# Splitting a folded weight in eight pieces, and one pair of products moved ahead of the last down product

### What does this kernel compute?

```
attn   = linear attention with complex decay        (4 x 8 heads, 768 steps, 48 columns)
x      = attn as 3072 rows of 384
expert = argmax(x @ w_gate); gate = its softmax weight     (8 experts)
x      = gate * (relu(x @ w1[expert]) @ w2[expert])        (384 -> 1024 -> 384)
a = x @ m1 ; b = x @ m2                                    (384 -> 1024 each)
out = (a * b) @ w3 @ w_out                                 (1024 -> 1024 -> 384)
```

### What was edited?

1. The folded weight is split in eight pieces of 384 columns. ACT casts piece j at item 3 + j (items 3 to 10), DVE subtracts piece j one item later (items 4 to 11), each at the end of its part of the item. `wfold_lo` now counts to 8.
2. The first group of rows of the second MLP is loaded by ACT, one DMA at the end of each of the items 14 to 17, in place of SP.
3. PE transposes the first group at the ends of items 28 (two blocks) and 29 (one block); ACT and DVE split them there.
4. The first pair of products of `both(0)` stands ahead of `down(30)`, and writes to banks 1 and 0. The second pair follows `down(30)` and writes b to bank 5, from which `copy_y(30)` reads, so it waits for that.

```
@@ constants
+        X2_ITEM = 14
+        def first_bank(n, j):
+            return 1 if (n, j) == (0, 0) else 2 + j % 2
+        def second_bank(n, j):
+            return 0 if (n, j) == (0, 0) else 4 + j % 2
@@ SP
-            sp.wait_ge(wfold_lo, 1)
-            for n in range(NB):
+            for n in range(1, NB):
@@ ACT
+            def upper_wfold(j):
+                act.wait_ge(wfold_loaded, 16)
+                nc.scalar.copy(wfold_half[0][:, j], wfold_sb[:, j]).then_inc(wfold_hi, 1)
+            def load_first_x2(t):
+                act.wait_ge(wfold_lo, NJ)
+                act.wait_ge(y_stored, 16 * ready_item(0))
+                act.dma_start(x2[:, 0, t], ys_d[t * P:(t + 1) * P, :]).then_inc(x2_loaded[0], 16)
...
-                if i == WFOLD_ITEM:
-                    act.wait_ge(wfold_loaded, 16)
-                    nc.scalar.copy(wfold_half[0], wfold_sb).then_inc(wfold_hi, 1)
+                if WFOLD_ITEM <= i < WFOLD_ITEM + NJ:
+                    upper_wfold(i - WFOLD_ITEM)
+                if X2_ITEM <= i < X2_ITEM + 4:
+                    load_first_x2(i - X2_ITEM)
+                if i == NS - 3:
+                    copy_x2(0, 0, 2)
+                if i == NS - 2:
+                    copy_x2(0, 2, KC)
             relu_h(NS - 1)
             store_rows(NS - 2)
-            copy_x2(0, 0, KC)
@@ DVE
+            def lower_wfold(j):
+                dve.wait_ge(wfold_hi, j + 1)
+                V.tensor_tensor(wfold_half[1][:, j], wfold_sb[:, j], wfold_half[0][:, j].bitcast(fp32), ALU.subtract
+                                ).then_inc(wfold_lo, 1)
...
-                if i == WFOLD_ITEM:
-                    dve.wait_ge(wfold_hi, 1)
-                    V.tensor_tensor(wfold_half[1], wfold_sb, wfold_half[0].bitcast(fp32), ALU.subtract).then_inc(wfold_lo, 1)
+                if WFOLD_ITEM < i <= WFOLD_ITEM + NJ:
+                    lower_wfold(i - WFOLD_ITEM - 1)
+                if i == NS - 3:
+                    lower_x2(0, 0, 2)
+                if i == NS - 2:
+                    lower_x2(0, 2, KC)
             copy_y(NS - 2)
-            lower_x2(0)
@@ PE
                 transpose_h(i)
+                if i == NS - 3:
+                    transpose_x2(0, 0, 2)
+                if i == NS - 2:
+                    transpose_x2(0, 2, KC)
             up(NS - 1)
             down(NS - 2)
-            transpose_x2(0, 0, KC)
             transpose_h(NS - 1)
-            down(NS - 1)
...
-                    elif j == 1:
+                    elif j == 0:
+                        pe.wait_ge(relu_done, 2 * NS)
+                        pe.wait_ge(xt_lo, NS)
+                    else:
                         pe.wait_ge(fy_copied, NS)
...
             pe.wait_ge(m_split, 4)
+            both(0, 0, 1)
+            down(NS - 1)
             for n in range(NB):
-                both(n)
+                both(n, 0 if n else 1, NJ)
```

More of the change, by code:

```diff
@@ L428, in bass_attention_moe_mlp @@
         WFOLD_ITEM = 3
+        X2_ITEM = 14
+        assert ready_item(0) < X2_ITEM and WFOLD_ITEM + NJ < X2_ITEM and X2_ITEM + 4 < NS - 3
         def x2_bank(n, kc):
             return kc % 2 if n else 6 + kc % 2
+        def first_bank(n, j):
+            return 1 if (n, j) == (0, 0) else 2 + j % 2
+        def second_bank(n, j):
+            return 0 if (n, j) == (0, 0) else 4 + j % 2
         def m3_buf(i):
@@ L1147, in copy_a_half @@
                         act.wait_ge(ab_ready, n * NJ + j - 1)
-                    nc.scalar.copy(a_sb[:, j % 2], psum[:, 2 + j % 2, :]).then_inc(a_copied, 1)
+                    nc.scalar.copy(a_sb[:, j % 2], psum[:, first_bank(n, j), :]).then_inc(a_copied, 1)
                     if j:
@@ L1572, in lower_ht, with lower_x2 @@
                     V.tensor_tensor(lo, psum[:, 3 + half, :], hi.bitcast(fp32), ALU.subtract).then_inc(ht_lo, 1)
-            def lower_x2(n):
-                for kc in range(KC):
+            def lower_wfold(j):
+                dve.wait_ge(wfold_hi, j + 1)
+                V.tensor_tensor(wfold_half[1][:, j], wfold_sb[:, j], wfold_half[0][:, j].bitcast(fp32), ALU.subtract
+                                ).then_inc(wfold_lo, 1)
+            def lower_x2(n, k0, k1):
+                for kc in range(k0, k1):
                     dve.wait_ge(x2_hi, n * KC + kc + 1)
@@ L1606, in mul_ab @@
                         dve.wait_ge(ab_lo, n * NJ + j - 1)
-                    V.tensor_tensor(ab_f[:, j % 2], psum[:, 4 + j % 2, :], a_sb[:, j % 2], ALU.mult).then_inc(ab_ready, 1)
+                    V.tensor_tensor(ab_f[:, j % 2], psum[:, second_bank(n, j), :], a_sb[:, j % 2], ALU.mult).then_inc(ab_ready, 1)
                     if j:
@@ L1614, in _ @@
                 if n < NB - 1:
-                    lower_x2(n + 1)
+                    lower_x2(n + 1, 0, KC)
         @block.tensor
@@ L1927, in _, with both @@
                 transpose_h(i)
+                if i == NS - 3:
+                    transpose_x2(0, 0, 2)
+                if i == NS - 2:
+                    transpose_x2(0, 2, KC)
             up(NS - 1)
             down(NS - 2)
-            transpose_x2(0, 0, KC)
             transpose_h(NS - 1)
-            down(NS - 1)
-            def both(n):
-                pe.wait_ge(x2_lo, KC * (n + 1))
-                for j in range(NJ):
+            def both(n, j0, j1):
+                if j0 == 0:
+                    pe.wait_ge(x2_lo, KC * (n + 1))
+                for j in range(j0, j1):
                     if n or j >= 2:
                         pe.wait_ge(ab_ready, n * NJ + j - 1)
-                    elif j == 1:
+                    elif j == 0:
+                        pe.wait_ge(relu_done, 2 * NS)
+                        pe.wait_ge(xt_lo, NS)
+                    else:
                         pe.wait_ge(fy_copied, NS)
-                    for m, bank in ((1, 4), (0, 2)):
+                    for m, bank in ((1, second_bank(n, j)), (0, first_bank(n, j))):
                         for kc in range(KC):
                             for x, y in TERMS:
-                                last = mm(psum[:, bank + j % 2, :], m_half[m][x][:, kc, j * P:(j + 1) * P], x2t[y][:, kc, :],
+                                last = mm(psum[:, bank, :], m_half[m][x][:, kc, j * P:(j + 1) * P], x2t[y][:, kc, :],
                                           start=(kc == 0 and x + y == 0), stop=(kc == KC - 1 and x == 1))
@@ L1968, in _ @@
                 if n == 0:
-                    pe.wait_ge(wfold_lo, 1)
+                    pe.wait_ge(wfold_lo, NJ)
                 project(n)
```

### What did one profiled run look like?

The page is one execution under the profiler, slowest core; times in us unless marked ns, Lnnn a source line. Parts: engine busy times, 40 slices in busy tenths (PEclk is TensorE's granted clock), DMA queues, the critical chain, the costliest instruction groups (busy, mean ns, idle before and its releaser), DMA issues.

```text
span 983.2 us, 17951 instructions
## 1 busy us (share of the span) xinstructions
PE 913.4 (93%) x6799; PEld 809.8 (82%) x6799; DVE 438.9 (45%) x705; ACT 409.6 (42%) x618; POOL 401.4 (41%) x230
## 2 busy tenths in 40 slices
PE   2789989889889999899999999999999999999996
PEld 2578888778778768798999999987888989898986
DVE  4978989889867322522222222222313131313130
ACT  5788888778663522322232222321313131312121
POOL 7647656766744347717437726700010101010101
PEclk9999999999999999999999999999999999999998
DMA  9624452552264375434253536201010102000000
GB/s 241 132 44 93 93 105 59 128 108 58 78 196 171 121 246 180 161 105 134 77 170 109 173 106 209 67 33 42 18 48 1 65 0 66 0 33 1 33 1 33
DMA packets 160151, 91.81 MB, mean 93 GB/s; under 512 B 128576, under 2 KB 152896, under 8 KB 160064
## 3 DMA queue, kind: packets, MB, share of 16 engines
q1 hardware_dynamic: 146912, 67.21, 25.5%
q10 hardware_dynamic: 10080, 13.89, 4.4%
q0 software_dynamic: 3072, 9.49, 2.5%
HBM read 71.77 MB, written 18.81 MB: 92 GB/s over the span
## 4 chain that ended last, share of the span: by engine, by line
PE 70%; DVE 14%; POOL 5%; issue 5%; ACT 4%; DMA 0%; SPq 0%; ACTq 0%; DVEq 0%; POOLq 0%
PE psum L1945 20%; PE psum L1882 13%; PE psum L1904 13%; PE psum L1957 10%; PE psum L425 6%; PE psum L1784 3%; DVE arena L1180 2%; PE psum L1717 2%; DVE arena L1258 2%; DVE arena L1209 1%; PE psum L1743 1%; POOL x_by_expert L715 1%; POOL arena L684 1%; DVE arena L1194 1%; DVE wfold_half L1592 1%
## 5 line engine op out<-in xcount | busy, mean ns | idle before, releaser
L1945 PE MATMUL psum<-x2t,ring 128*128 128x512 f32 x864 | 197.1, 389 | 0.0
L1945 PEld LDWEIGHTS psum<-x2t,ring 128*128 128x128 f32 x864 | 162.1, 188 | 33.5
L425 PE MATMUL psum<-arena 128*128 128x128 f32 x925 | 127.2, 279 | 32.0 <-DVE arena L1180 19.4
L817 POOL DMA_INDIRECT out_dram<-arena x24 | 23.1, 963 | 319.4 <-ACT arena L1158 319.4
L425 PEld LDWEIGHTS psum<-arena 128*128 128x128 f32 x925 | 107.3, 143 | 46.8 <-POOL arena L652 19.3
L1882 PE MATMUL psum<-ring,f_xt 128*128 x558 | 137.2, 400 | 4.4 <-DVE f_xt L1566 4.4
L1904 PE MATMUL psum<-ring,f_ht 128*128 x744 | 137.1, 339 | 2.0 <-DVE f_ht L1572 2.0
L1904 PEld LDWEIGHTS psum<-ring,f_ht 128*128 128x128 f32 x744 | 128.1, 188 | 2.4 <-issue 2.3
L1882 PEld LDWEIGHTS psum<-ring,f_xt 128*128 128x128 f32 x558 | 103.7, 190 | 26.0 <-issue 4.9
L1607 DVE TENSOR_TENSOR ab_f<-psum,a_sb 128x512 f32<-128x512 f32 x48 | 33.2, 692 | 204.6 <-ACT a_sb L1148 204.6
L1957 PE MATMUL psum<-wfold_half,ab 128*128 128x384 f32 x576 | 102.8, 336 | 0.0
(11 more groups left out here) (180 smaller groups left out, 1363.8 us busy)
## 6 DMA issues: line engine op xcount, KB each, us to landing
stage<-in_moe_w_dram SPq DMA_DIRECT2D x16, 1536.0 KB, 7.2
y_dense<-arena ACTq DMA_DIRECT2D x31, 194.0 KB, 2.3
arena<-x_by_expert ACTq DMA_DIRECT2D x28, 194.0 KB, 2.5
arena<-y_dense SPq DMA_DIRECT2D x24, 194.0 KB, 3.8
arena<-in_a_re_dram SPq DMA_DIRECT2D x24, 192.0 KB, 3.7
arena<-in_a_im_dram SPq DMA_DIRECT2D x24, 192.0 KB, 3.9
arena<-in_q_dram SPq DMA_DIRECT2D x24, 192.0 KB, 2.7
arena<-in_k_dram SPq DMA_DIRECT2D x24, 192.0 KB, 3.4
```

Source lines behind the costliest of these rows:

```text
L425: return nc.tensor.transpose(psum[:, bank, c0:c0 + P], src, ident)
L1945: last = mm(psum[:, bank + j % 2, :], m_half[m][x][:, kc, j * P:(j + 1) * P], x2t[y][:, kc, :], start=(kc == 0 and x + y == 0), stop=(kc = ...
```

### What were the times without the change?

| | |
|---|---|
| median of 3 runs | 989.5 us (988.66 to 989.72) |
| the profiled execution's own time | 984.87 us |
| its span, first to last instruction | 983.2 us |
| mean granted TensorE clock | 0.991 |
| PE busy | 913.4 us, 93% of the span |
| DVE, ACT, POOL busy | 438.9, 409.6, 401.4 us |

### Did it help?

The edit saved 0.55% of the run time.

The changed kernel takes 982.63 us (median of 5 runs, 982.06 to 983.98), the kernel before 988.66 us beside it (5 runs, 987.39 to 989.72): ratio 0.9945, 95% interval 0.9929 to 0.9960. The forecast was 983.5 us, by a gain of 6.0. The medians are 6.03 apart; the ratio gives a gain of 5.4 us, and its interval 4.0 to 7.0.

The account below looks back on a forecast made before the run. PE, busy 93% of the span, was taken as the bound. Split -5.37 + 2.8 = -2.6 us and turn -4.32 + 0.9 = -3.4 make -6.0: 983.5 us, 8-in-10 range 980.3 to 986.8.

Parts of the forecast that it names:

- The loss at the split, 5.37 us: `up(4)` to `up(6)`: 24.33 us in place of 18.96, by a 3.45 us wait and slow `up(5)`; all won back.
- DVE and POOL take turns for whole instructions: Folded weight's split: DVE's subtraction stands until POOL's instruction is over, so cutting in eight doesn't shorten that wait; -6.0 us.
- The rival in which pieces don't wait: Split: by sharing, or DVE first each time, pieces never wait for POOL; -8.8 us, 980.7 us; chance 0.17.
- Pieces 3, 4 and 7: 0.88, 0.55 and 0.88: After `up(8)`, `up(9)` and `up(12)`: pieces land behind POOL's subtraction, making the next `up` late by these us.
- Piece 0: too close to call, half of 0.99: After `up(5)`: 0.99 us late if POOL starts first, 0.02 or less if DVE does; 0.5 taken.
- The turn, -3.4: Turn to the second MLP: both old waits go, 4.32 us, and a new wait for `copy_y(30)` costs 0.9.
- The new gap: After `down(30)`: the second pair waits for `copy_y(30)`, 0.85 or 1.17 us by kind of start; 0.9 taken.
- The clock: PE behind new gaps: no fall counted; rival had 1.6 us each for 3 or 4 gaps, about 988.9 us, chance 0.06.
- POOL wins the handover: Rival, pieces 3 and 7: POOL's queued cast and next subtraction go first, 9.6 us more each; 993.1 or 1002.7; chance 0.09.
- The sum: Whole kernel: -2.6 us for the pieces and -3.4 for the turn make -6.0 us, 983.5 us; chance 0.62.
- The recorded bounds: Bounds given for the summed gain of -6.0 us: -5.2 and -6.7.

Follow-up runs that it names:

- e2: The changed kernel with the folded weight split in one go at item 3, as before; turn as changed: 985.67 us, ratio 0.9965.
- e3: The kernel before with the whole split of the folded weight at item 6 in place of item 3: 984.54 us, ratio 0.9960.
- e5: The changed kernel with sixteen pieces of 192 columns in place of eight of 384, first x2 loads six items later: 986.15 us, ratio 0.9969.
- e4: The changed kernel with each of DVE's eight pieces ahead of `lower_ht` in place of behind it: 980.79 us, ratio 0.9920.
- e1: The kernel before with the folded weight split in eight pieces and nothing else of the change: 988.63 us over 11 runs, ratio 0.9994.

### Why was the prediction right, by its own steps?

**The loss at the split, 5.37 us, goes whole.** Right. `up(5)` is on time and the low clock is gone, in the changed kernel and in every variant without the wait; e2 has both back. The size was 0.1 too high: the two items take 9.52 + 9.54 = 19.06 us undisturbed (e3), not 18.96, so the loss was 5.27.

**DVE and POOL take turns for whole instructions.** Right, and shown from three sides: a piece of 384 columns lasts 0.55 us alone and 7.1 to 7.2 behind a subtraction; one of half the size lasts only 0.2 us less there (e5); the subtraction of 3072 columns shrinks from 7.98 to 3.36 us by standing elsewhere (e3). The rival in which pieces don't wait is out. The rule of the Trainium skill ("SBUF — State Buffer", "Who interferes with whom"), an exclusive lock between a DVE instruction with two SBUF inputs and a GpSimd one that reads SBUF, agrees. This also narrows what was said of the engines at the start, that one waits for another only by a semaphore. The 7.18 us of a piece with 0.55 us of work are a wait for POOL with no semaphore of its own: it counts as the instruction's duration and stands in no list of waits.

**Pieces 3, 4 and 7: 0.88, 0.55 and 0.88.** Measured 0.90, 0.44 and 0.90. Piece 4 is less late because the cast was held up by 0.33 us, not 0.40, and the subtraction behind it came 12.25 us after `up(8)` (456.03 - 443.78), not 12.36.

**Piece 0: too close to call, half of 0.99.** It is 0.98 late: POOL was first, by 0.06 us (416.72 and 416.78). This is the term that was mis-sized most, a toss-up entered at half its price: 3.2 us for the pieces where 2.8 was forecast, near the upper bound of 3.3. The pieces give back 3.2 of 5.4 us, and e4 shows that all but 0.1 of it was avoidable.

**The turn, -3.4.** Measured -3.3: from the last eight transposes to the second pair were 671.85 + 4.12 - 661.28 = 14.69 us and are 674.93 - 664.86 = 10.07, less what the moved transposes cost, 10.39 - 9.52 = 0.87 and 9.98 - 9.54 = 0.44 us in their items. Those are 1.31 where 1.18 was counted. So -3.31, and -3.28 in e2. The new gap is 0.87 where 0.9 was taken.

**The clock.** Right that gaps of 0.9 us don't bring it down, in any execution seen. But the row on which this step rested, that 1.70 and 2.04 us "left it at 1.00", was read from a single execution. In two of seven it fell behind them, at a cost of 1.57 us, which the change saves there. So -3.3 is what the turn is worth when the clock holds, and some 1.6 us more when it doesn't. The forecast got away with counting nothing for it.

**POOL wins the handover.** It didn't. Where a cast was queued behind the subtraction, at pieces 3 and 7 of the changed kernel and at four pieces of e5, the waiting DVE piece went ahead of it each time. In e4 it went ahead of the queued subtraction behind each of the four casts that it met. Behind the other blocked pieces POOL had nothing queued.

**The sum.** By the terms it is -5.27 + 3.15 - 3.3 = -5.4 us, by the stretch -5.40, by the runs' ratio of 0.9945 -5.4, and the forecast was -6.0. The gain was put some 0.4 too high in the pieces, 0.1 in the split and 0.1 in the turn. That the medians are 6.03 apart, so near to the forecast, is luck. The recorded bounds have one slip: by their own terms the lower one is -5.37 + 2.3 - 4.32 + 0.85 = -6.5, not -6.7. Nothing hangs on it.

What stays open: e1's ratio over 11 runs, 0.9994 with an upper gain of 1.5 us, is less than its stretch gives in the undisturbed execution (2.06 us) and agrees with the execution in which the clock fell (0.5). e3's 4.0 us by the ratio likewise stand nearer to 3.7 than to 5.27. Both would follow if the clock fell more often at the old turn once the low stretch at `up(5)` is gone: two of four executions have it so, against none of three of the kernel before. Seven executions are too few to show that. The first 370 us, which are the same in all of these kernels, scatter by 5 us in the start of `up(0)` (365.04 to 370.06), and hide differences of this size.

### What carries over to other kernels?

Before cutting a long instruction into pieces, find out whether it is long by work or by waiting. If it waits for another engine's instruction, each piece that lands behind one waits for all of it, and the number of meetings counts far more than the size: a different place is worth more than a finer cut. Here the cure was to move the piece to where the other engine's instruction is a short one, or idle.

When a block is moved ahead to cover a wait, look at what it covered before: `copy_y(30)` lost its cover. Swapping the two halves of the next pair, one of which did not need the bank that `copy_y(30)` reads, gave it back.

Compare two traces over a stretch that holds the change and begins at a common event. The spans here differed by 1.0 us, the stretch by 5.4.

### What was not expected of the hardware?

The granted clock behind the same two waits (1.70 and 2.04 us, 5.3 us from first to last, with only twelve transposes of 1.53 us between them) stayed at 1.00 in five executions and fell in two, to a mean of 0.71 over the 24 products that follow. The program can be the same: the pieces alone took 6.00 us for them in one execution and 4.43 in another. What decides it is open. Behind a single wait of 3.45 us it fell in all four executions seen; behind gaps of 1 us or less in these stages in none.

A waiting DVE instruction that had been held up for a whole POOL instruction got in ahead of POOL's next one, already queued, each time: two casts took 3.08 us in place of 2.75 in the changed kernel, four took 2.88 with the half-size pieces, and in e4 four subtractions took 7.00 to 7.03 in place of 6.81.
